# Attention units moved to other gaps of an MLP, and a small PSUM copy moved behind three larger ones

**Profiler page.** One profiled execution on the slowest core, in us unless ns is written; L12 is line 12 of the kernel. 1 busy time (PEld: TensorE's weight loads), 2 busy tenths in 40 slices (PEclk: granted clock), 3 DMA queues, 4 the chain that ended last, 5 costly groups with the idle time before them and its releaser, 6 DMA issues.

```text
span 426.8 us, 10448 instructions
## 1 busy us (share of the span) xinstructions
PE 397.4 (93%) x4324; PEld 376.5 (88%) x4324; DVE 260.5 (61%) x523; ACT 169.5 (40%) x349; POOL 149.8 (35%) x165
## 2 busy tenths in 40 slices
PE   1767889899998999899999999999999999999997
PEld 1766778789898999799989999999899999899996
DVE  4986669799445575355634434114797762697762
ACT  3788455576223565123341112112564220565210
POOL 2998432979603553002000106672026010026000
PEclk9998999999999999999999999999999999999999
DMA  8990237654433000000041393540000003000002
GB/s 276 414 410 25 83 145 238 235 168 134 129 140 140 2 3 3 2 2 2 2 167 57 101 396 96 159 118 2 0 2 1 2 6 106 0 0 2 0 20 92
DMA packets 13080, 41.36 MB, mean 97 GB/s; under 512 B 1512, under 2 KB 5610, under 8 KB 12266
## 3 DMA queue, kind: packets, MB, share of 16 engines
q1 hardware_dynamic: 9648, 24.16, 17.3%
q0 software_dynamic: 1008, 13.01, 7.9%
q10 hardware_dynamic: 2378, 3.54, 2.4%
HBM read 37.16 MB, written 4.72 MB: 98 GB/s over the span
## 4 chain that ended last, share of the span: by engine, by line
PE 85%; DVE 4%; issue 3%; ACT 3%; POOL 2%; DMA 1%; SPq 0%; DVEq 0%; ACTq 0%; POOLq 0%
PE PS L1335 23%; PE PS L1337 22%; PE PS L1336 22%; PE PS L1363 5%; PE PS L1419 2%; PE PS L1397 2%; DMA R<-r_dram 1%; PE PS L1384 1%; PE PS L1430 1%; DVE ST L1005 1%; PE PS L1367 1%; DVE TF L1014 1%; POOL R L508 1%; PE PS L1536 1%; ACT RM L683 1%
## 5 line engine op out<-in xcount | busy, mean ns | idle before, releaser
L1157 DVE SCALAR_TENSOR_TENSOR HL<-PS,HH 128x384 fp32r<-128x384 f32 x48 | 26.7, 557 | 79.3 <-ACT HH L823 79.3
L823 ACT ACTIVATE HH<-PS 128x384 fp32r<-128x384 f32 x48 | 23.6, 491 | 94.0 <-PE PS L1337 93.8
L1335 PE MATMUL PS<-W2H,HH 128*128 128x384 f32 x144 | 49.9, 347 | 0.0
L1337 PE MATMUL PS<-W2H,HL 128*128 128x384 f32 x144 | 48.2, 335 | 0.0
L1336 PE MATMUL PS<-W2L,HH 128*128 128x384 f32 x144 | 48.2, 334 | 0.0
L1335 PE MATMUL PS<-UTH,W1H 128*128 128x384 f32 x138 | 47.6, 345 | 0.0
L1337 PE MATMUL PS<-UTH,W1L 128*128 128x384 f32 x138 | 46.2, 335 | 0.0
L1336 PE MATMUL PS<-UTL,W1H 128*128 128x384 f32 x138 | 46.1, 334 | 0.0
L508 POOL TENSOR_TENSOR R<-R,WP 128x384 f32<-128x384 f32 x40 | 39.2, 982 | 12.4 <-ACT UR L685 7.5
L970 DVE TENSOR_TENSOR KW<-KW,WP 128x384 f32<-128x384 f32 x40 | 30.8, 772 | 7.9 <-PE PS L1363 7.3
L1337 PE MATMUL PS<-SGH,ZL 128*128 128x384 f32 x96 | 32.1, 334 | 0.0
(11 more groups left out here) (164 smaller groups left out, 983.5 us busy)
## 6 DMA issues: line engine op xcount, KB each, us to landing
KW<-kw_dram SPq DMA_DIRECT2D x6, 768.0 KB, 6.2
RAW<-w_dram SPq DMA_DIRECT2D x12, 384.0 KB, 4.6
R<-r_dram SPq DMA_DIRECT2D x8, 384.0 KB, 5.6
V<-v_dram SPq DMA_DIRECT2D x8, 288.0 KB, 6.6
W1H<-w_dram POOLq DMA_DIRECT2D x1, 2304.0 KB, 9.8
W2H<-w_dram POOLq DMA_DIRECT2D x1, 2304.0 KB, 9.7
SGH<-w_sgt_dram POOLq DMA_DIRECT2D x1, 2304.0 KB, 11.7
RAW<-w_sgt_dram SPq DMA_DIRECT2D x6, 384.0 KB, 3.3
```

The lines of the kernel that those rows point to most:

```text
L823: act.activation(HH[:, f % HSLOT, :], hidden_bank(n, f), ACT.Relu).then_inc(s_hh, 1)
L1157: dve.scalar_tensor_tensor(HL[:, f % HSLOT, :], hidden_bank(n, f), 0.0, HH[:, f % HSLOT, :].bitcast(F32), ALU.max, ALU.subtract).then_inc( ...
L1335: pe.matmul(dst, lh, rh, start=start, stop=False)
L1337: return pe.matmul(dst, ll, rh, start=False, stop=stop)
```

**Starting point.**

| what | value |
|---|---|
| median of 3 runs | 429.67 us |
| the profiled execution, its own time | 428.79 us |
| its span | 426.8 us |
| mean granted TensorE clock | 0.996 |
| TensorE busy | 397.4 us (93%) |
| VectorE, ScalarE, GpSimd busy | 260.5, 169.5, 149.8 us |
| TensorE's share of the chain that ended last | 85% |

**Reference program.**

```python
def _attn_ref(r, k, v, w, u):              # (2, 8, 768, 48) each, u (8, 48)
    state = zeros((B, H, 48, 48))
    for t in range(S):
        cur = einsum('bhd,bhe->bhde', u[None] * kt, vt)
        y[:, :, t] = einsum('bhd,bhde->bhe', rt, state + cur)
        state = wt[:, :, :, None] * state + einsum('bhd,bhe->bhde', kt, vt)

def _moe_ref(x, w_ch1, w_ch2):             # x (2, 768, 384)
    mixed = real(fft(fft(x, axis=1), axis=2))
    u = x + mixed
    un = (u - mean(u)) / sqrt(var(u) + 1e-06)
    return u + relu(un @ w_ch1) @ w_ch2    # 384 -> 1536 -> 384

def _moe2_ref(x, w_in, g_ln, w_sg, b_sg, w_out):
    h = gelu(x @ w_in)
    u, v = split(h)
    v_n = layernorm(v) * g_ln
    v_s = einsum('ts,bsd->btd', w_sg, v_n) + b_sg[None, :, None]
    return x + (u * v_s) @ w_out
```

**Change tried.** Level 0 of pair 5 goes from the gap behind channel block 0 to the gap behind channel block 1 of the transform of batch 0. In the plan of the MLP, the preparation of pair 6 goes from the gap behind the outer part of pair 5 to the empty gap ahead of its inner part; level 0 of pair 6 stays in its gap. The preparation and level 0 of pair 7, levels 1 to 5 of pair 6 and 7, and the first three units of the tail of pair 6 come one gap earlier; an empty gap now stands ahead of the inner part of pair 6, which stays in its gap, as does all that follows. For batch 1, ScalarE copies the middle row out of PSUM after the three high parts instead of before them, and TensorE's third transposition no longer waits for that copy.

```diff
         plan = {("tokens", 3): [("first", 4)],
-                ("channels", 0): [("first", 5)],
+                ("channels", 1): [("first", 5)],
                 ("channels", 6): [("level", 4, 1)]}
...
         def tail(q, more):
-            late = [[]] if q % 2 else []
+            late = [] if q == 4 else [[("prepare", 6)]] if q == 5 else [[]]
             return [[("kt", q)] + more, [("kv", q), ("chain", q, 1, 5)], [("chain", q, 6, 10)]] + late + [[("within", q)], [("across", q)]]
...
-        units += [[("prepare", 6)], [("first", 6)], [], [], [("prepare", 7)], [("first", 7)]]
+        units += [[], [("first", 6)], [], [("prepare", 7)], [("first", 7)]]
         for lev in range(1, NLEV):
             units += [[], [("level", 6, lev)]] if lev in (1, 3) else [[("level", 6, lev)]]
...
-            attend(("channels", 0))
+            attend(("channels", 1))
...
-                    keep_middle(n // 2)
+                    if n == 0:
+                        keep_middle(0)
                     for t in range(TT):
                         high_u(n, t)
+                    if n:
+                        keep_middle(1)
                     keep_mixed(n // 2)
...
                 if b == 0:
-                    attend(("channels", 0))
+                    attend(("channels", 1))
...
                 for t in range(TT):
-                    if t == 2:
-                        pe.wait_ge(s_mr, b + 1)
+                    if b == 0 and t == 2:
+                        pe.wait_ge(s_mr, 1)
                     transpose_u(2 * b, t)
```

**Estimate beforehand.** TensorE was taken to bound the kernel, idle only at four small waits. The terms -0.8 - 0.95 - 1.0 - 0.35 + 0.6 gave -2.5 us, so 427.2 us, with a range of 426.0 to 428.7 us.

**Outcome.** Change in run time: -0.53%.

The changed kernel took 427.75 us (median of 22 runs, 425.94 to 432.1) against 430.26 us for the kernel before, run beside it (22 runs, 428.05 to 433.18). The ratio is 0.9947, with a 95% interval of 0.9927 to 0.9967: 2.3 us less, with 1.4 to 3.1 us inside the interval. That the kernel is faster is shown; whether by more or by less than 0.5% is not (the interval reaches from 0.33% to 0.73%). The profiled execution took 426.7 us and its span was 424.7 us, at a granted clock of 0.996.

The account below looks back on a forecast made before the run.

Parts of the forecast that it names:

- Level 0 of pair 5: Batch 0's transform: TensorE's 0.98 us wait for pair 4's mask goes behind channel block 1, most of it kept: -0.8 us.
- Preparation of pair 6: MLP gaps: with ScalarE preparing four gaps ahead, the 0.96 us wait of level 0 of pair 6 goes: -0.95 us.
- Inner part of pair 6: MLP: its 1.03 us wait goes, as the state chain's second half moves a gap earlier: -1.0 us.
- Middle row of batch 1: Ahead of the MLP in batch 1: copying it (0.57 us) behind the high parts gives back about 0.35 us.
- Level 0 of pair 7 at the start of chunk 1: Where chunk 1 is transposed: four query copies precede the last high parts, low parts end later, chunk 1 starts 0.6 us late.
- The shifted levels: Levels moved a gap earlier in the MLP: they keep their spacing, so nothing is expected from them.
- The way in which the prediction saw a slower kernel: Last high and low parts held up 2.4 us, shifted levels wait another 2 us: 430.5 to 431.9 us; slower by over 0.5%: 0.05.
- the four gains: TensorE's waits at level 0 of pair 5, level 0 and inner part of pair 6, middle row: -0.8, -0.95, -1.0, -0.35 us.

**Why the prediction was right.**

The prediction gave 427.2 us, a gain of 2.5 us counted from 429.67 us; 427.75 us were measured, a gain of 2.3 us against 430.26 us for the kernel before in the same rounds. The cause of the gain is that three waits of TensorE of about 1 us each, and 0.3 us ahead of chunk 2, were taken off an engine that had next to no other slack there (4.2 us of waits in the 350 us from 76 us on). Part of it was given back near the new places (0.59 and 0.65 us), and half a kernel of dense products behind them gave nothing more back: from the start of chunk 2 to the last matmul, 204.5 us, the changed kernel moved by 0.03 us against the kernel before. The parts add up, within the error of the reading. Measured from the transform's first product to the last matmul, the moves in the gaps of the MLP alone gained 1.51 us, level 0 of pair 5 moved alone 0.39 us and the copy of the middle row moved alone 0.38 us, in sum 2.28 us; all together gained 2.20 us.

Term by term:

- **Level 0 of pair 5, predicted -0.8 us: this term was mis-sized, it is worth -0.4 us.** The wait of 0.98 us did go, and TensorE's third transposition of batch 0 came 1.03 us earlier. The prediction followed VectorE only to the centring of the rows and, finding that in time, took the gain as kept. But 0.60 us were given back in the next levels. Moved 0.9 us forward, VectorE's key decay began at 85.81 us while GpSimd was still making low parts (until 86.77 us), and took 1.37 us where it had taken 0.55 us behind them; the masks behind it came late, and TensorE waited 0.32 and 0.40 us for them. With GpSimd's low part moved out of the way the decay took 0.55 us again and both waits were gone. The Trainium skill, "SBUF — State Buffer", section "SBUF: two separate sides", says that a VectorE operation with two inputs in SBUF and a GpSimd operation that reads SBUF exclude each other for a whole instruction. The trace agrees with that rule: the decay ended at 87.18 us, 0.41 us after the low part.
- **Preparation of pair 6, predicted -0.95 us: right.** Four gaps ahead, ScalarE has prepared it at 127.1 us while level 0 starts at 135.73 us. The place gained 1.02 us; with this preparation moved alone, 1.13 us were gained by the end, and chunk 1 had no wait.
- **Inner part of pair 6, predicted -1.0 us: right.** The state chain now ends at 173.59 us, ahead of the inner part at 175.10 us; between chunk 1's first product and that point the kernel gained 1.10 us.
- **Middle row of batch 1, predicted -0.35 us: right.** With this copy alone put behind the high parts, the first product of chunk 2 came 0.34 us earlier and the last matmul 0.38 us. The wait in front of that product grew from 0.61 to 0.72 us all the same: a wait is what is left between two moving ends, and the interval from the first transposition of batch 1 to the product shrank from 2.17 to 1.87 us.
- **Level 0 of pair 7 at the start of chunk 1, predicted +0.6 us: right, in size and in cause.** The stretch from level 0 of pair 6 to the first product of chunk 1 took 9.78 us instead of 9.13 (+0.65), with a new wait of 0.40 us on the last low part. The prediction blamed the four query copies of ScalarE ahead of the last high parts. The changed kernel's timeline bears it out: the second two copies wait for TensorE's level 0 of pair 7, start at 142.83 us and hold the last two high parts until 143.94 us; the low parts behind them end at 145.45 us, and chunk 1 starts at 145.50 us, 0.73 us after the product ahead of it where 0.17 us is usual. That is 0.56 of the 0.65 us; the other 0.1 us is spread over the new order of products. With the transpositions and their parts placed ahead of pair 7's level, the wait was gone, but only 0.24 us came back by chunk 1 and 0.38 us by the end, because that order makes the third transposition wait for a low part that the preparation of pair 7 delays. This last step is read from the timeline and was not tried.
- **The shifted levels, predicted 0: right.** From chunk 1 to the transform of batch 1 the list of waits in the changed kernel has nothing, and the levels of pairs 6 and 7 took no longer than before: what was gained from the start of chunk 1 to the inner part of pair 6, 1.10 us, is a little more than the wait of 1.03 us that went.

The way in which the prediction saw a slower kernel, 430.5 to 431.9 us, needed a hold-up of 2.4 us at the start of chunk 1 and 2 us of new waits in the levels. That place cost 0.65 us and the levels of pairs 6 and 7 nothing. The one give-back that was missed, 0.6 us at pairs 4 and 5, was of the same kind but small; that the gains at pair 6 came out 0.17 us larger than predicted made up for some of it. That the total came out closer than its worst term is luck. The 431.9 us do not follow from the prediction's own terms either: 429.67 us less the four gains (3.1 us), plus 2.4 and 2 us, is 431.0 us.

The chances are not settled by the result: it gave 0.56 to a gain of more than 0.5% and 0.39 to a smaller change, and the interval around the measured 0.53% takes in both.

**What to carry to other kernels.**

When an engine is busy without slack, each of its waits can be read off the timeline and was here worth about its length, if the unit is moved to a gap by which all its inputs are done. The price stands where the unit lands: look at the next two operations of every engine on both sides of the new place, those of GpSimd as well, since an operation moved 0.9 us forward can fall on one it used to miss. To judge changes of this size, set two traces beside each other from a common product just ahead of the change: here that separated parts of 0.4 us, where 22 timed runs left an interval of 1.7 us.

**What the runs showed of the hardware.**

Whether a VectorE operation with two SBUF inputs takes 0.55 or 1.37 us depended on the microsecond at which it began. In the timeline of the kernel before, the level 0 decay of pair 5 shows the same:

```profile
79.01 2.29 DVE L970 TENSOR_TENSOR KW<-KW 128x384 f32<-128x384 f32 x1
...
78.08 1.81 POOL L526 TENSOR_TENSOR W1L<-RAW,W1H 128x768 fp32r<-128x768 f32 x1
79.86 1.02 POOL L508 TENSOR_TENSOR R<-R,WP 128x384 f32<-128x384 f32 x1
```

It took 2.29 us while two GpSimd operations followed each other until 80.88 us, and ended at 81.30 us, 0.42 us after them. The two traces, before and changed, have 48 such key decays from 76 us on. In 33 a GpSimd operation was running when the decay began, and each of these, 0.58 to 2.31 us long, ended 0.41 or 0.42 us after the end of a GpSimd operation; the other 15 took 0.55 to 0.60 us. The low parts of the transposition, one input in PSUM and one in SBUF, were not held up: each of the three at 84.40 us of the changed kernel took 0.55 or 0.56 us with GpSimd running all through, and so did each of the three at 216.08 us with GpSimd idle. The same page of the Trainium skill, in its section "Who interferes with whom", says that an operation with at most one SBUF input does not meet GpSimd, unless it runs in a mode that uses both ports; the trace agrees.

The granted clock of the attention phase differed from run to run. The windows view from 30 to 76 us (length, busy time of PE, PEld, DVE, ACT and POOL, granted clock, DMA share, GB/s) has it for the kernel with level 0 of pair 5 alone:

```profile
30.00:76.00 46.00, 40.66 (x921) 37.40 (x919) 33.77 (x87) 23.96 (x50) 20.70 (x26) 0.81 0.34 126
```

and for the kernel with the plan alone:

```profile
30.00:76.00 46.00, 38.23 (x1032) 34.72 (x1029) 36.93 (x94) 26.35 (x55) 24.87 (x31) 1.00 0.39 142
```

No part of the change acts before 76 us, yet the transform's first product started at 70.23 us in the first and at 66.68 us in the second. At 0.81 TensorE spent part of the stretch at the lower of its two levels, 1.2 GHz instead of 2.4. The attention ahead of the transform keeps it busy with small products and short waits (38.23 of 46 us busy at the full clock). This difference of 3.55 us is more than the whole effect of the change, and such differences are why a single execution, 432.02 us for the first of the two, says nothing of a change of 0.4 us. From 76 to 424 us the granted clock was 1.00 in every trace. The clock's mean over the stretch is not the whole of it: the kernel before and the changed kernel with the low part moved both have 0.96 there, and their transforms start at 66.63 and 68.41 us. What decides whether the clock falls in a given run stays open.
